# The start of a fused pooled-attention and two-FFN kernel in another order: queries ahead of values, a staging area of its own for four weight chunks, and w_in and w_out signalled apart

### What is the reference?

```python
k_p = k.reshape(B, H, Sp, pool, D).mean(axis=3)          # B, H, S, D = 8, 8, 576, 64; pool = 8
v_p = v.reshape(B, H, Sp, pool, D).mean(axis=3)
scores = scale * np.matmul(q, k_p.transpose(0, 1, 3, 2))
attn = np.exp(scores - np.max(scores, axis=-1, keepdims=True))
attn = attn / (np.sum(attn, axis=-1, keepdims=True) + 1e-09)
x = np.matmul(attn, v_p).transpose(0, 2, 1, 3).reshape(B * S, H * D)   # 4608 x 512
h = x @ moe_w_in;  x = (h - np.tanh(h)) @ moe_w_out                    # 512 x 2048, 2048 x 512
h = x @ moe2_w_in; out = (h * np.cos(h)) @ moe2_w_out
```

### Which lines change?

Everything lies in the prelude and in the signals that lead out of it. The third unit's queries are loaded ahead of the values of batch 0, and these are loaded in halves of their heads, the second side of the partitions by ScalarE's queue. The first four weight chunks (three before) get a staging area in the upper half of w_in_lo, so that their loads wait for nothing. The two halves of a chunk (w_in, w_out) are split and signalled apart, and of chunks 0 to 2 the w_out halves, and chunk 3 as a whole, are split later; AHEAD, the distance at which the first tile splits chunks, is 4 and was 5. The order of the units' steps on each engine differs, 16 idle transposes stand between the third and fourth scores, and for batch 1 GpSimd copies the pooled keys into place right after pooling them and no longer behind the values.

```diff
+        w_in_at = nc.sbuf_base
+        early = nc.alloc_sbuf_tensor_at("early", [P, CH // 4, 2 * D], F32, offset=w_in_at + CH // 2 * D * 4)
...
-        EARLY = 3
-        AHEAD = 5
-        WSTAGE1 = [temps[:, 2 * i:2 * i + 2, :].rearrange("p a b -> p (a b)") for i in (0, 2, 1)]
+        BETWEEN = 16
+        EARLY = CH // 4
+        AHEAD = 4
+        WSTAGE1 = [early[:, i, :] for i in range(EARLY)]
... load_w
             elif c >= EARLY + 2:
-                eng.wait_ge(w_split, c - 1)
+                eng.wait_ge(w_out_split, c - 1)
             elif c >= EARLY:
-                eng.wait_ge(x_split, 2)
-            elif c == 2:
-                eng.wait_ge(scores_done, 3)
-            elif c == 0:
-                eng.wait_ge(first_summed, 2)
+                eng.wait_ge(pv_done, 2)
...
+        def first_side(eng, a):
+            for half in range(2):
+                eng.dma_start(v_first[a * MAIN:(a + 1) * MAIN, half * HALF:(half + 1) * HALF, :],
+                              main_rows(0, a, half)).then_inc(first_loaded[2 + half], 16)
... sync engine
             load_q(0, 1)
+            load_q(0, 2)
             first_part(2)
-            load_q(0, 2)
+            load_q(0, 3)
             sp.wait_ge(zeroed, 4)
             load_rest(0)
-            load_q(0, 3)
             load_w(sp, 0, 0)
             load_w(sp, 0, 1)
             load_kv(1, 0)
...
             load_w(sp, 0, 4)
+            load_w(sp, 0, 5)
             load_kv(1, 2)
-            load_w(sp, 0, 5)
             load_kv(1, 3)
             load_q(1, 0)
-            load_w(sp, 0, 6)
             load_kv(1, 4)
... GpSimd, prepare(b), between keys and values
+                if isinstance(b, int) and b == 1:
+                    spread_keys(b)
... TensorE
-                pe.wait_ge(w_split, CH * layer + c + 1)
+                pe.wait_ge(w_in_split if layer == 0 else w_out_split, CH * layer + c + 1)
... output
+                if isinstance(t, int) and t == 0:
+                    pe.wait_ge(w_out_split, c + 1)
...
-            for u in range(4):
-                scores(0, u, u)
+            scores(0, 0, 0)
+            scores(0, 1, 1)
+            scores(0, 2, 2)
+            keep_busy(h_ps[:, 0, 0:P], BETWEEN)
+            scores(0, 3, 3)
             turn(0, 0)
+            turn(1, 1)
             values(0, 0, 0)
-            turn(1, 1)
             turn(2, 2)
             values(0, 1, 1)
+            turn(3, 3)
             values(0, 2, 2)
-            turn(3, 3)
             values(0, 3, 3)
... ScalarE
+            act.wait_ge(first_loaded[1], 16)
+            first_side(act, 1)
             exps(0, 0)
             exps(1, 1)
+            exps(2, 2)
             copy_turned(0, 0)
-            exps(2, 2)
+            exps(3, 3)
+            copy_turned(1, 1)
             first_x_hi(0)
-            copy_turned(1, 1)
-            exps(3, 3)
             copy_turned(2, 2)
+            copy_turned(3, 3)
             first_x_hi(1)
-            w_hi(0, 0)
+            w_in_hi_part(0, 0)
             first_x_hi(2)
-            copy_turned(3, 3)
-            w_hi(0, 1)
             first_x_hi(3)
-            w_hi(0, 2)
             act.sem_inc(y_free, KB)
-            w_hi(0, 3)
-            w_hi(0, 4)
+            w_in_hi_part(0, 1)
+            w_out_hi_part(0, 0)
+            w_in_hi_part(0, 2)
             exps(4, 0)
-            act.wait_ge(w_split, EARLY)
             chunk1(0, 0)
+            w_out_hi_part(0, 1)
             copy_turned(4, 0)
             chunk1(0, 1)
             stage_x(0, 4, 0)
+            w_out_hi_part(0, 2)
+            w_hi(0, 3)
             body(0, 0, 0, attend=True, first=True)
... VectorE
             find_max(0, 0)
+            find_max(1, 1)
             dve.wait_ge(first_loaded[2], 32)
             dve.tensor_reduce(v_main[:, 0:HALF, :], v_first[:, 0:HALF, :].rearrange("p i (q d) -> p i d q", q=POOL),
                               AX.X, ALU.add).then_inc(first_summed, 1)
-            find_max(1, 1)
+            find_max(2, 2)
             dve.wait_ge(zeroed, 8)
             normalise(0, 0)
-            find_max(2, 2)
+            find_max(3, 3)
             normalise(1, 1)
-            find_max(3, 3)
             normalise(2, 2)
+            normalise(3, 3)
             first_x_lo(0)
-            normalise(3, 3)
             first_x_lo(1)
-            w_lo(0, 0)
+            w_in_lo_part(0, 0)
             first_x_lo(2)
-            w_lo(0, 1)
             first_x_lo(3)
-            w_lo(0, 2)
-            w_lo(0, 3)
             find_max(4, 0)
-            w_lo(0, 4)
+            w_in_lo_part(0, 1)
+            w_out_lo_part(0, 0)
+            w_in_lo_part(0, 2)
             normalise(4, 0)
             chunk1(0, 0)
+            w_out_lo_part(0, 1)
             chunk1(0, 1)
+            w_out_lo_part(0, 2)
+            w_lo(0, 3)
             body(0, 0, 0, attend=True, first=True)
```

More of the change, by code:

```diff
@@ L81, in sem @@
             return ctx.enter_context(nc.semaphore(name))
-        w_in_hi, w_in_lo = (sb(f"w_in_{s}", [P, CH, KB, P], F32R) for s in ("hi", "lo"))
+        w_in_hi = sb("w_in_hi", [P, CH, KB, P], F32R)
+        w_in_at = nc.sbuf_base
+        w_in_lo = sb("w_in_lo", [P, CH, KB, P], F32R)
+        early = nc.alloc_sbuf_tensor_at("early", [P, CH // 4, 2 * D], F32, offset=w_in_at + CH // 2 * D * 4)
         w_out_hi = sb("w_out_hi", [P, CH, D], F32R)
@@ L134, in pooled_attention_two_ffn_kernel @@
         att_ps = [ps[:, 0:2, :].rearrange("p a b -> p (a b)") for ps in (unit_ps, y_ps, y_ps[:, 2:4, :], h_ps)]
-        w1_loaded = [sem(f"w1_loaded{i}") for i in range(3)]
+        w1_loaded = [sem(f"w1_loaded{i}") for i in range(4)]
         w1b_loaded = [sem(f"w1b_loaded{i}") for i in range(2)]
         w2_loaded = [sem(f"w2_loaded{i}") for i in range(2)]
-        w_hi_done = sem("w_hi_done")
-        w_split = sem("w_split")
+        w_in_hi_done = sem("w_in_hi_done")
+        w_out_hi_done = sem("w_out_hi_done")
+        w_in_split = sem("w_in_split")
+        w_out_split = sem("w_out_split")
         x_loaded = [sem(f"x_loaded{i}") for i in range(KB)]
@@ L186, in pooled_attention_two_ffn_kernel @@
         x_stored = [sem(f"x_stored{i}") for i in range(2)]
-        first_loaded = [sem(f"first_loaded{i}") for i in range(3)]
+        first_loaded = [sem(f"first_loaded{i}") for i in range(4)]
         first_summed = sem("first_summed")
@@ L252, in stage_of @@
             if c < EARLY:
-                return WSTAGE1[c % 3], w1_loaded[c % 3], 32 * (c // 3 + 1)
+                return WSTAGE1[c], w1_loaded[c], 32
             return WSTAGE1B[c % 2], w1b_loaded[c % 2], 32 * ((c - EARLY) // 2 + 1)
@@ L273, in load_w @@
                 if c >= 2:
-                    eng.wait_ge(w_split, CH + c - 1)
+                    eng.wait_ge(w_out_split, CH + c - 1)
             elif c >= EARLY + 2:
-                eng.wait_ge(w_split, c - 1)
+                eng.wait_ge(w_out_split, c - 1)
             elif c >= EARLY:
-                eng.wait_ge(x_split, 2)
-            elif c == 2:
-                eng.wait_ge(scores_done, 3)
-            elif c == 0:
-                eng.wait_ge(first_summed, 2)
+                eng.wait_ge(pv_done, 2)
             eng.dma_start(stage[:, 0:KB * P].rearrange("p (k f) -> p k f", k=KB),
@@ L285, in load_w, with key_rows, main_rows @@
             eng.dma_start(stage[:, KB * P:KB * P + D], w_out[c * P:(c + 1) * P, :]).then_inc(loaded, 16)
+        def key_rows(b, a):
+            return v[b].rearrange("(a i) (k q) d -> a k i (q d)", a=2, q=POOL)[a]
+        def main_rows(b, a, half):
+            return key_rows(b, a)[0:MAIN, half * HALF:(half + 1) * HALF, :]
+        def first_side(eng, a):
+            for half in range(2):
+                eng.dma_start(v_first[a * MAIN:(a + 1) * MAIN, half * HALF:(half + 1) * HALF, :],
+                              main_rows(0, a, half)).then_inc(first_loaded[2 + half], 16)
         @block.sync
@@ L322, in load_kv @@
                 if part < 4:
-                    lo = HALF * (part - 2)
                     for a in range(2):
                         sp.dma_start(kv_raw[a * MAIN:(a + 1) * MAIN, 0:HALF * ROW].rearrange("p (i w) -> p i w", i=HALF),
-                                     key_rows(b, a)[0:MAIN, lo:lo + HALF, :]).then_inc(kv_loaded, 16)
+                                     main_rows(b, a, part - 2)).then_inc(kv_loaded, 16)
                     return
                 load_rest(b)
-            def key_rows(b, a):
-                return v[b].rearrange("(a i) (k q) d -> a k i (q d)", a=2, q=POOL)[a]
             def load_rest(b):
@@ L345, in first_part @@
                     return
-                for a in range(2):
-                    sp.dma_start(v_first[a * MAIN:(a + 1) * MAIN, :, :], key_rows(0, a)[0:MAIN, :, :]
-                                 ).then_inc(first_loaded[2], 16)
+                first_side(sp, 0)
             def store_x(b, u):
@@ L478, in place_rest, with spread_keys @@
                 pool.wait_ge(vx_ready, b + 1)
```

(50 more changed lines are left out.)

### What did one profiled run look like?

One profiled execution on the slowest core, in us unless ns is written; L12 is line 12 of the kernel. 1 busy time (PEld: TensorE's weight loads), 2 busy tenths in 40 slices (PEclk: granted clock), 3 DMA queues, 4 the chain that ended last, 5 costly groups with the idle time before them and its releaser, 6 DMA issues.

```text
span 1716.8 us, 27407 instructions
## 1 busy us (share of the span) xinstructions
PE 1691.8 (99%) x9698; PEld 1380.9 (80%) x9698; DVE 1161.3 (68%) x1981; ACT 886.5 (52%) x2079; POOL 118.6 (7%) x151
## 2 busy tenths in 40 slices
PE   6899999999999999999999999999999999999999
PEld 5678787888878788888888888888888888888887
DVE  6787666666666666665688676766666767676665
ACT  6676666666666666664666343434343434333333
POOL 3301202021120200000000000000000000000000
PEclk8899999999999999999999999999999999999999
DMA  7523113131221312020233010000000010101000
GB/s 200 163 83 105 53 47 109 50 92 34 90 66 46 108 43 61 20 83 1 73 99 106 17 40 10 34 16 25 24 17 32 6 42 0 49 0 49 0 25 25
DMA packets 91803, 92.03 MB, mean 54 GB/s; under 512 B 9824, under 2 KB 61024, under 8 KB 91744
## 3 DMA queue, kind: packets, MB, share of 16 engines
q1 hardware_dynamic: 85696, 86.53, 16.5%
q10 hardware_dynamic: 6048, 4.72, 0.9%
HBM read 63.96 MB, written 27.26 MB: 53 GB/s over the span
## 4 chain that ended last, share of the span: by engine, by line
PE 97%; DVE 1%; DMA 1%; ACT 1%; issue 0%; SPq 0%
PE h_ps L559 46%; PE y_ps L575 46%; PE unit_ps L627 2%; PE unit_ps L601 1%; PE unit_ps L610 1%; DMA v_first<-v 1%; DMA y_stage<-w_out 0%; ACT fourth L745 0%; ACT arena L745 0%; DVE v_main L966 0%; DVE g_lo L856 0%; DVE arena L921 0%; DVE temps L869 0%; ACT arena L752 0%; DVE fourth L924 0%
## 5 line engine op out<-in xcount | busy, mean ns | idle before, releaser
L559 PE MATMUL h_ps<-x_hi,w_in_hi 128*128 128x512 f32 x1152 | 458.2, 398 | 1.4 <-DVE x_lo L929 1.4
L559 PE MATMUL h_ps<-x_lo,w_in_hi 128*128 128x512 f32 x1152 | 450.4, 391 | 0.0
L559 PE MATMUL h_ps<-x_hi,w_in_lo 128*128 128x512 f32 x1152 | 450.2, 391 | 0.0
L559 PEld LDWEIGHTS h_ps<-x_hi,w_in_hi 128*128 128x128 f32 x1152 | 217.0, 188 | 50.4 <-issue 5.0
L559 PEld LDWEIGHTS h_ps<-x_hi,w_in_lo 128*128 128x128 f32 x1152 | 216.9, 188 | 46.5
L559 PEld LDWEIGHTS h_ps<-x_lo,w_in_hi 128*128 128x128 f32 x1152 | 217.1, 188 | 43.0
L729 ACT ACTIVATE temps<-temps 128x512 f32<-128x512 f32 x144 | 91.2, 633 | 286.1 <-DVE temps L894 286.1
L866 DVE TENSOR_TENSOR temps<-temps,h_ps 128x512 f32<-128x512 f32 x144 | 99.1, 688 | 201.4 <-ACT temps L715 201.1
L575 PE MATMUL y_ps<-g_hi,w_out_hi 128*128 128x512 f32 x576 | 230.4, 400 | 0.3 <-DVE g_lo L856 0.3
L575 PE MATMUL y_ps<-g_lo,w_out_hi 128*128 128x512 f32 x576 | 226.4, 393 | 0.0
L575 PE MATMUL y_ps<-g_hi,w_out_lo 128*128 128x512 f32 x576 | 225.3, 391 | 0.0
(11 more groups left out here) (130 smaller groups left out, 2135.5 us busy)
## 6 DMA issues: line engine op xcount, KB each, us to landing
arena<-q_t SPq DMA_DIRECT2D x38, 256.0 KB, 3.3
y_t<-y_stage SPq DMA_DIRECT2D x36, 256.0 KB, 2.3
x_raw<-y_t SPq DMA_DIRECT2D x36, 256.0 KB, 3.8
out<-y_stage SPq DMA_DIRECT2D x36, 256.0 KB, 2.1
arena<-k_t SPq DMA_DIRECT2D x15, 576.0 KB, 3.9
x_raw<-x_t SPq DMA_DIRECT2D x32, 256.0 KB, 3.7
arena<-v SPq DMA_DIRECT2D x28, 256.0 KB, 3.9
x_t<-arena SPq DMA_DIRECT2D x28, 256.0 KB, 2.4
```

What stands on the lines that cost most here:

```text
L559: last = pe.matmul(h_ps[:, c % 2, :], w[:, c, k, :], x[:, k, :], start=(k == 0 and i == 0), stop=(k == KB - 1 and i == 2))
```

### How long did it take before?

| | |
|---|---|
| time, median of 3 executions | 1717.59 us (1714.77 to 1719.0) |
| the profiled execution: own time, span | 1718.59 us, 1716.8 us |
| mean granted TensorE clock | 0.991 of full speed |
| busy: PE, DVE, ACT, POOL | 1691.8, 1161.3, 886.5, 118.6 us |
| PE busy in 0 to 25, 25 to 40, 40 to 50, 50 to 60 us | 13.80, 12.58, 6.19, 6.23 us |
| granted clock in the same stretches | 0.75, 0.84, 0.67, 0.67 |
| PE busy and clock in 60 to 70, 85 to 100 us | 9.98 us at 0.98, 15.00 us at 1.00 |

### Did it help?

The edit hardly moved the run time (-0.29%).

The changed kernel takes 1711.0 us (median of 11 executions, 1710.44 to 1712.53), beside 1715.81 us (1712.33 to 1719.0) for the kernel before on the same chip: a ratio of 0.9971, 95% interval 0.9963 to 0.9980. That is 4.8 us faster, where 12.6 us had been forecast. The profiled execution is the slowest of the eleven (1712.53 us); its span is 1710.8 us and its mean clock 0.995.

A forecast was written before the change was run, and what follows sets the result against it. The prediction took the matrix engine to work without pause from 60.97 us, so earlier first output matmuls and healed half clock set the gain. Terms of 3.8, about 4, 2.5 and 2.3 us sum to 12.6: 1717.6 to 1705 us, range 1699 to 1711.

The forecast's parts named there:

- What bounds the kernel, and where the gain is read: From 60.97 us the matrix engine works without pause; the gain is earlier first output matmuls (55.90 us) plus half clock healed.
- The wait of batch 1's scores for the keys, 3.8 us: Batch 1's scores wait 3.77 us for pooled keys GpSimd copies behind all values; copying them at once saves 3.8 us.
- The fifth unit's exponentials, which stood behind weight casts, 4 us: Fifth unit's exponentials start at 38.60 us behind a staged-weight wait and five chunks' casts; only three casts remain, saving about 4 us.
- An earlier start through the load of batch 0's values in halves, 2.5 us: The 9.56 us values transfer heads the chain; halving over two queues, queries ahead and earlier fourth exponentials save 2.5 us.
- One of two chunks at the lower clock healed, 2.3 us: Hidden chunk 2 and first output chunk take 5.00 and 5.07 us instead of 2.72; shorter pauses heal one, 2.3 us.
- The sum: The four savings before the first output matmuls add to 12.6 us: 1717.6 - 12.6 = 1705 us.
- a look at batch 1's values alone: Batch 1's values are not the next wall: complete soon after 53.90 us, wanted some 17 us after the first output chunk starts.
- the last three terms: Savings from the fifth unit's exponentials (about 4 us), the halved values load (2.5 us) and one healed chunk (2.3 us).
- The weight splits put off into the first tile, a microsecond: Weight splits moved from the prelude into the first tile may cost a microsecond.
- the forecast's way to 1719 us: New weight loads crowd out batch 1's keys and values; late splits delay hidden chunks 3 to 5; 1719 us, slower 0.03.

### Why was the prediction wrong in size and right in direction?

The main cause of the measured 4.8 us is one line of the change: GpSimd copies batch 1's pooled keys right after pooling them. With that alone the kernel before takes 1711.33 us (a ratio of 0.9969, 0.9958 to 0.9980), and the changed kernel without it takes 1716.73 us, as much as the kernel before (1.0005, 0.9996 to 1.0014). All other parts together, the staging area, the new orders, the split signals, brought nothing that the end shows: without the early copy what they won went into a wait of 10.2 us for the keys, and with it into one of 4.43 us for batch 1's first queries, whose load the change left where it was. The forecast was 12.6 us, as a sum of four terms. Point by point:

- *What bounds the kernel, and where the gain is read.* The forecast read the gain from the start of the first output matmuls, behind which TensorE has no more pauses. That was right: they came 5.0 us earlier (50.83 instead of 55.83 us), and the time fell by 4.8 us.
- *The wait of batch 1's scores for the keys, 3.8 us.* Right, and a little small: the early copy alone is worth 5.1 us (1711.33 beside 1716.47 us), because the output chunk behind it then starts without a pause and runs at the full clock too.
- *The fifth unit's exponentials, which stood behind weight casts, 4 us.* Right where it acts: they start 4.8 us earlier (33.84 instead of 38.60 us). On TensorE it is less: a wait of 3.13 us for that unit is gone, and hidden chunk 2 gets a new one of 1.30 us for VectorE.
- *An earlier start through the load of batch 0's values in halves, 2.5 us.* Too large. Their reduction starts later than before (15.19 instead of 13.55 us), and the first hidden matmul is only 1.0 us earlier (33.08 instead of 34.09 us). The second half of the partitions is issued by ScalarE's queue only at 6.52 us, where the sync engine had issued all from 3.19 us; that this is the cause is likely, not shown.
- *One of two chunks at the lower clock healed, 2.3 us.* Right in number: hidden chunk 2 takes 3.0 us (42.22 to 45.23) instead of 5.00. The first output chunk stays at 5.02 us, because of the new pause.
- *The sum.* This is the step that failed. It added four terms as if no other wait could take their place, and put the next wait at nothing after a look at batch 1's values alone. The scores need keys and queries, and the load of the queries stood in the sync engine's queue behind a load that waits for GpSimd: issued at 44.12 us before and at 44.37 us after, untouched by everything that the change moved. In the kernel before that did no harm, since TensorE was busy until 50.89 us. After the change TensorE is there at 45.23 us and waits until 49.66 us. So of 5.7 us won ahead of the scores 4.4 were lost there, and the first output chunk ran at the lower clock. That gives the whole account: the last three terms brought 5.7 us instead of 8.8, the wait for the queries took 4.4, and 12.6 - 3.1 - 4.4 is 5.1 us, beside 5.0 read from the traces. With the query load moved ahead of the values the wait is gone. The place was visible before: the load stands in the diff's own context lines, behind `load_kv(1, 3)`.
- *The weight splits put off into the first tile, a microsecond.* In the changed kernel they cost nothing that shows, and the forecast's way to 1719 us, waits of hidden chunks 3 to 5 for them, did not come: behind the wait for the queries TensorE has none. Once that wait is gone, a microsecond is too small: with the query load moved, the time falls only to 1708.78 us although the output starts 6.0 us earlier, because VectorE is then busy without a break from 44.8 to 50.4 us and TensorE waits 1.83 us for it. To move one split behind the next chunk's work as well changed nothing (1709.33 us; waits of 0.81, 1.43 and 2.53 us). To cut VectorE's w_out splits to a few columns, with the query load moved, gave 1705.53 us.

So the forecast 1705 us lies two walls further on. One, the queue order, can be removed by moving a line, and is worth 2 to 3 us (1711.0 to 1708.78 us, or 2.9 us by the ratios; their intervals, 0.9963 to 0.9980 and 0.9941 to 0.9968, just touch). The other is VectorE's work in the first tile, worth 3 to 4 us more where these splits are left out. The rest of the change does pay behind the first wall: with keys and queries early the kernel before takes 1711.82 us, and 1708.78 us with the reworked prelude, though the intervals of these two ratios overlap a little (0.9960 to 0.9981, 0.9941 to 0.9968). How much of VectorE's work another engine could take over was not tried, nor was the load of batch 0's values put back alone.

On the queue, the Trainium skill, "DMA: Bandwidth & Descriptors", section "Anatomy of one DMA — SWDGE (gpsimd) path", says that DMA engines do not wait on semaphores, and that the wait is made by the issuing sequencer ahead of dispatch. The trace agrees, here for the sync engine's queue: it stands at the loads of the values (line 338) for 11.1 us in two waits for GpSimd, and the queries, which wait for nothing that is not there by 31.7 us, go out only after.

### What carries over to other kernels?

When one input of a stage comes earlier, list all its inputs and the issue time of each load, and follow each back through its queue: a load that is free to go may stand behind one that waits. Gains ahead of a point where several inputs meet do not add; the time is that of the last arrival, and a pause costs a second time if the clock falls in it. Before work is put off into a stage, look how full that stage's second engine is.

### What did the runs show of the hardware?

- The clock. After a pause of 4.43 us the scores ran at a granted clock of 0.50, and the chunk of 12 matmuls behind them took 5.02 us at 0.55, where 2.72 us is usual. With the query load moved, the chunk behind a pause of 1.83 us began at the full clock, fell after three matmuls and took 4.57 us; yet with one split moved as well a pause of 2.53 us, soon after one of 1.43 us, was followed by a chunk at 1.00. The length of the pause alone does not tell.
- VectorE beside GpSimd. In the changed kernel line 913 took 1.76 us instead of its usual 0.68 us, where it started 0.07 us after a GpSimd addition of 1.27 us; with the query load moved GpSimd's addition came later, and the same instance took 0.68 us:

```profile
39.56 1.27 POOL L468 TENSOR_TENSOR arena<-arena 128x512 f32<-128x512 f32 x1 [3.73 <-DMA arena<-v]
39.63 1.76 DVE L913 SCALAR_TENSOR_TENSOR temps<-temps 128x512 f32<-128x512 f32 x1
```

  The Trainium skill, "SBUF — State Buffer", section "Who interferes with whom", says that a VectorE instruction with two inputs in SBUF contends with a GpSimd instruction that reads SBUF. The trace agrees, with 1.1 us for this one. Where the w_out splits were cut to 8 columns, one of them took 1.18 us, from 40.00 us on, beside a GpSimd addition from 39.86 to 41.14 us, and twelve of the fifteen 0.14 to 0.16 us.
